# A fused attention and MLP kernel on one core: the second MLP product by seven sums in nine blocks, with the first product's split weights read back from DRAM

## The chip, the core and the metric

The kernel runs on one core of a Trainium2 chip. Five engines work side by side, each with its own in-order instruction queue: TensorE (PE; PEld is its weight load), VectorE (DVE), ScalarE (ACT), GpSimd (POOL) and SyncE (SP), which here issues every DMA. They wait for one another through semaphores. The metric is the device time of one execution in microseconds, the median of several.

## The reference, cut to what matters

```python
def _moe2_ref(x, U, V, w_ch1, w_ch2):      # second layer; the first has a layer norm in place of U, V
    xt = x.transpose(0, 2, 1)
    u = x + (xt @ U @ V).transpose(0, 2, 1)
    return u + np.maximum(u @ w_ch1, 0.0) @ w_ch2

x = attention(q, k, v, g_q, g_k)           # 4 x 12 heads x 448 x 64, with RMS norms
x = _moe_ref(x, g_ln, w_ch1, w_ch2)        # x: 4 x 448 x 768, w_ch1: 768 x 3072, w_ch2: 3072 x 768
x = _moe2_ref(x, U, V, w_ch1b, w_ch2b)
```

All data is fp32. Every product of the MLPs is done in three matmuls on split operands: each operand is cut into a rounded high part (`_hi`, made by ACT as a copy to fp32r) and the rest (`_lo`, made by DVE as a subtraction), and high x high, high x low and low x high are added in PSUM.

## The kernel before

After the attention (some 400 us) come four **stages**: two for the first MLP (batches 0 and 1, then 2 and 3) and two for the second. A stage has six **blocks** (`j`), each for 512 of the 3072 hidden columns. A block is two **groups** (`g`) of the first product, then the second product.

A group (`"G"`) computes a 2 x 2 block product with seven products instead of eight, by Winograd's sums (`P1` to `P7`, in the order `P1, P7, P6, P5, P2, P3, P4`). The two batches and the two halves of the 768 input columns are the two dimensions. Each of the seven takes 3 (chunks of 128) x 3 (split parts) = 9 matmuls of 448 columns. POOL makes the four weight sums (`weight_sum`), ACT and DVE split all seven weights (`weight_high`, `weight_low`, 384 wide) into a ring of eight slots, and DVE adds the products up (`combine`) to four tiles of the hidden layer, which ACT and DVE rectify and split (`hidden_high`, `hidden_low`).

The second product (`"M"`) is done plainly in all 24 blocks: twelve products of 12 matmuls each. Their weights are split 256 wide. After each pair DVE adds two banks of PSUM to the accumulator `acc` (`gather`).

The order is written out by hand. `prods` lists all products; TensorE runs them in that order, and every other engine walks the same list. At step n an engine does what tables put there (`high_at`, `low_at`, `sums_at`, `reload_at`): the high part of product n+4, the low part of product n+3, a weight sum some steps ahead. Since `combine(n)` and `gather(n)` wait for product n, DVE at step n is close behind TensorE. In stages 1 and 2 the low-rank mixing of the second MLP's input goes on beside the products, one item every 22 steps (`mixing`): in it TensorE waits four times for a low part `xs_lo` and once for `mix` of DVE, each written one step before. SP loads the raw weights, 768 KB at a time, into `w_raw0` and `w_raw1` by turns.

Of the kernel before, what the change touches and what calls it, by code (L numbers as in the profile page):

```python
# [5 lines left out]
F32 = mybir.dt.float32  # L6
# [23 lines left out]
def mixer_kernel(nc, qkv, q_t, g_qk2, g_ln, u_lr, v_lr, w1, w2, out_t):  # L30
# [26 lines left out]
    def j_no(q):  # L57
        return prods[q][1] * NJ + prods[q][2]
# [5 lines left out]
    for q, (kind, s, n, k) in enumerate(prods):  # L64
# [18 lines left out]
    for q in range(Q):  # L83
        kind, _, _, k = prods[q]
        if k == 0 or kind == "M" and k == 6:
            runs.append([])
        runs[-1].append(q)
        run_of.append(len(runs) - 1)
    high_at, low_at, sums_at, reload_at = {}, {}, {}, {}
    for r, run in enumerate(runs):  # L90
        for q in run:
            high_at.setdefault(q - 4, []).append(q)
            low_at.setdefault(q - 3, []).append(q)
        if prods[run[0]][0] == "G":
            for k, at in ((P5, -5), (P7, -5), (P6, -4), (P3, 0)):
                sums_at.setdefault(run[0] + at, []).append((r, k))
        reload_at.setdefault(run[-1] - 2, []).append(r)
    sum_no = {}
    for at in sorted(sums_at):
        for what in sums_at[at]:  # L100
            sum_no[what] = len(sum_no)
# [4 lines left out]
    def group_run_before(r):  # L106
        return next((n for n in range(r - 1, -1, -1) if prods[runs[n][0]][0] == "G"), None)

    RING = 8


    store_at = {}
# [35 lines left out]
    MIX_FROM, MIX_STEP, ITEMS = 4, 22, 2 * HC  # L148

    def mix_of(q):  # L150
# [3 lines left out]
        m, off = divmod(q - number["G", s, 0, 0] - MIX_FROM, MIX_STEP)  # L154
# [18 lines left out]
    with ExitStack() as ctx:  # L173
# [86 lines left out]
        w_in = [sem(f"w_in{i}") for i in range(2)]  # L260
        make_in = [[sem(f"make_in{c}_{n}") for n in range(4)] for c in range(HC)]
# [122 lines left out]
        def outs_done(s, j, d):  # L384
            return 12 * (s * NJ + j) + 2 * (d + 1)


        def read_out(eng, q, n=0):
            kind, s, j, k = prods[q]
            if kind == "M":  # L390
                eng.wait_ge(ev_done, outs_done(s, j, OUTS[k][0]) - 1 + n)
            elif k == P1:
                eng.wait_ge(p1_done, g_no(q) + 1)
            elif k == P2:
                eng.wait_ge(hlo_done, cut(g_no(q), C11))
            else:
                eng.wait_ge(comb_done, 5 * g_no(q) + COMB[k])


        def ended(q):  # L400
            return g_no(q) if 0 <= q < Q and prods[q][0] == "G" and prods[q][3] == P4 else None

        with nc.Block() as block:
            @block.sync
            def _(sp):
# [16 lines left out]
                def load_weights(r):  # L422
                    if r >= len(runs):
                        return
                    if r >= 2:
                        sp.wait_ge(wlo_done, runs[r - 2][-1] + 1)
                    kind, s, n, k = prods[runs[r][0]]
                    src = w1[s // 2, n].rearrange("p a c -> p (a c)") if kind == "G" else w2[s // 2, n, k // 6]
                    sp.dma_start(w_raw[r % 2][:].rearrange("p a c -> p (a c)"), src).then_inc(w_in[r % 2], 16)

                def load_made(s, c, n):
# [7 lines left out]
                    else:  # L439
# [6 lines left out]
                        if c == 2:  # L446
                            sp.wait_ge(hlo_done, 4 * NG * s)
# [34 lines left out]
                for what, n in seq:  # L482
# [17 lines left out]
                    if what != "step":  # L500
# [3 lines left out]
                        for r in reload_at.get(n, ()):  # L504
                            load_weights(r + 2)
# [759 lines left out]
```

## Time and profile before

| | |
|---|---|
| median of 3 runs | 1702.59 us (1702.48 to 1703.29) |
| the profiled execution | 1701.09 us |
| its span, first to last instruction | 1699.2 us, granted clock 1.000 |
| TensorE busy | 1660.1 us, 98% |
| DVE, ACT, POOL busy | 1093.7, 703.5, 484.7 us |
| moved by DMA | 149.29 MB, 88 GB/s on the mean |

Busy time of matmuls overlaps, as each is shown until its end while the next one has begun; the distance from one to the next is read from stretches of many. The same holds in part for DVE and ACT. A releaser is the instruction whose signal ended a wait.

### The profile page before, as it was taken

How to read it: one execution, taken by the hardware profiler on the slowest of the kernel's cores; microseconds unless marked ns; L12 is line 12 of the kernel's file. 1: busy time of each engine (PE TensorE's matmuls, PEld its weight loads, DVE VectorE, ACT ScalarE, POOL GpSimd, SP SyncE). 2: the span in 40 equal slices, each digit the busy share in tenths (PEclk: the TensorE clock that was granted, in tenths of full speed). 3: DMA queues.
4: the chain of work that ended last, by engine and by line, in shares of the span. 5: the costliest groups of instructions: out<-in, count | busy, mean ns of one | idle time of the engine just before them, and what ended most of it. 6: DMA issues, size and time to landing. Idle time of an engine off the chain costs nothing.

```text
span 1699.2 us, 27419 instructions
## 1 busy us (share of the span) xinstructions
PE 1660.1 (98%) x10040; PEld 1481.5 (87%) x10040; DVE 1093.7 (64%) x2072; ACT 703.5 (41%) x1648; POOL 484.7 (29%) x434
## 2 busy tenths in 40 slices
PE   9989988999999999999999999999999999999999
PEld 7766666688999999999999999999999999999998
DVE  6887788856455659665556496655554966455654
ACT  5778888843233324332233243323322432223321
POOL 5666777621101114211111142110111321111110
PEclk9999999999999999999999999999999999999999
DMA  4222334222121124422222145222211441111112
GB/s 123 77 77 83 94 109 126 67 97 65 62 80 62 56 73 156 146 78 78 78 78 76 42 168 177 77 65 90 80 51 66 165 172 50 62 57 57 56 56 84
DMA packets 54867, 149.29 MB, mean 88 GB/s; under 512 B 6000, under 2 KB 36848, under 8 KB 54736
## 3 DMA queue, kind: packets, MB, share of 16 engines
q1 hardware_dynamic: 54736, 147.55, 26.6%
q8 instruction: 82, 1.34, 0.3%
q14 instruction: 49, 0.40, 0.1%
HBM read 122.75 MB, written 24.77 MB: 87 GB/s over the span
## 4 chain that ended last, share of the span: by engine, by line
PE 81%; DVE 1%; ACT 1%; issue 0%; DVEq 0%; ACTq 0%
PE mm_ps L772 41%; PE mm_ps L762 36%; PE mm_ps L719 1%; PE sc_ps L784 1%; PE sc_ps L794 1%; PE sc_ps L706 1%; PE mm_ps L698 1%; PE sc_ps L740 0%; PE sc_ps L802 0%; ACT e_t L871 0%; DVE h_lo L1102 0%; PE sc_ps L728 0%; ACT e_nat L859 0%; DVE x_nat L1015 0%; DVE mm_ps L1036 0%
## 5 line engine op out<-in xcount | busy, mean ns | idle before, releaser
L772 PE MATMUL mm_ps<-h_hi,w_hi 128*128 128x448 f32 x1152 | 423.2, 367 | 0.0
L772 PE MATMUL mm_ps<-h_hi,w_lo 128*128 128x448 f32 x1152 | 421.1, 366 | 0.0
L772 PE MATMUL mm_ps<-h_lo,w_hi 128*128 128x448 f32 x1152 | 421.1, 366 | 0.0
L1135 DVE TENSOR_TENSOR acc<-mm_ps,acc 128x448 f32<-128x448 f32 x288 | 166.1, 618 | 362.8 <-PE mm_ps L772 362.8
L762 PE MATMUL mm_ps<-in_hi,w_hi 128*128 128x448 f32 x1008 | 371.4, 368 | 0.0
L762 PE MATMUL mm_ps<-in_hi,w_lo 128*128 128x448 f32 x1008 | 368.4, 365 | 0.0
L762 PE MATMUL mm_ps<-in_lo,w_hi 128*128 128x448 f32 x1008 | 368.3, 365 | 0.0
L909 ACT ACTIVATE w_hi<-w_raw 128x256 fp32r<-128x256 f32 (+1 forms) x480 | 204.6, 452 | 189.3 <-PE mm_ps L772 168.4
L772 PEld LDWEIGHTS mm_ps<-h_hi,w_lo 128*128 128x128 f32 x1152 | 216.4, 188 | 17.7
L772 PEld LDWEIGHTS mm_ps<-h_lo,w_hi 128*128 128x128 f32 x1152 | 216.5, 188 | 17.2
L772 PEld LDWEIGHTS mm_ps<-h_hi,w_hi 128*128 128x128 f32 x1152 | 216.4, 188 | 17.1
L1089 DVE TENSOR_TENSOR w_lo<-w_raw,w_hi 128x256 fp32r<-128x256 f32 (+1 forms) x480 | 228.9, 489 | 0.6 <-ACT w_hi L909 0.3
L943 ACT ACTIVATE h_hi<-ht 128x448 fp32r<-128x448 f32 x144 | 83.4, 579 | 289.1 <-DVE ht L1120 155.7
L762 PEld LDWEIGHTS mm_ps<-in_hi,w_lo 128*128 128x128 f32 x1008 | 189.3, 188 | 15.5
L762 PEld LDWEIGHTS mm_ps<-in_lo,w_hi 128*128 128x128 f32 x1008 | 189.5, 188 | 14.7
L762 PEld LDWEIGHTS mm_ps<-in_hi,w_hi 128*128 128x128 f32 x1008 | 189.4, 188 | 14.6
L623 POOL TENSOR_TENSOR w_s<-w_raw,w_s 128x384 f32<-128x384 f32 x48 | 50.8, 1058 | 510.4 <-DVE w_lo L1089 510.4
L623 POOL TENSOR_TENSOR w_s<-w_raw 128x384 f32<-128x384 f32 x48 | 56.9, 1186 | 476.4 <-DMA w_raw<-in_w 407.1
L859 ACT ACTIVATE e_nat<-mm_ps,nbias,rs 112x448 f32<-112x448 f32 x192 | 137.1, 722 | 12.6 <-DVE nbias L1042 12.3
L1102 DVE SCALAR_TENSOR_TENSOR h_lo<-ht,h_hi 128x448 fp32r<-128x448 f32 x144 | 109.0, 757 | 32.2 <-ACT h_hi L943 32.1
L909 ACT ACTIVATE w_hi<-w_s 128x384 fp32r<-128x384 f32 x144 | 73.9, 516 | 116.1 <-POOL w_s L623 68.7
L1036 DVE TENSOR_REDUCE mm_ps<-mm_ps 112x2 f32<-112x896 f32 x96 | 104.8, 1092 | 17.8 <-PE mm_ps L698 17.3
(105 smaller groups left out, 1960.1 us busy)
## 6 DMA issues: line engine op xcount, KB each, us to landing
w_raw<-in_w SPq DMA_DIRECT2D x96, 768.0 KB, 4.4
qk<-in_qkv SPq DMA_DIRECT2D x23, 448.0 KB, 4.2
acc<-xres SPq DMA_DIRECT2D x6, 1344.0 KB, 9.4
qt_raw<-in_q_t SPq DMA_DIRECT2D x24, 224.0 KB, 3.1
v<-in_qkv SPq DMA_DIRECT2D x24, 224.0 KB, 2.6
xnrm<-st_n SPq DMA_DIRECT2D x24, 224.0 KB, 2.0
xres<-acc SPq DMA_DIRECT2D x24, 224.0 KB, 2.2
xa<-xres SPq DMA_DIRECT2D x24, 224.0 KB, 2.7
```

The costliest lines, as they stand in the source:

```text
L623: nc.gpsimd.tensor_tensor(out, in0, in1, op).then_inc(sum_done, 1)
L698: last = nc.tensor.matmul(mm_ps[:TP, 2 * (n % 2) + h, :S], a[rows, t % 2, i * TP:(i + 1) * TP], b[rows, t % 2], start=a is q_hi and b is k ...
L706: last = nc.tensor.transpose(to[:TP, c * TP:(c + 1) * TP], e_nat[:, n % 3, h, c * TP:(c + 1) * TP], ident[:TP, :TP])
L762: last = nc.tensor.matmul(bank(q), w[a][:, c * P:(c + 1) * P], x[:, k, c], start=k not in ONTO and c == 0 and p == 0, stop=c == HC - 1 and ...
L772: last = nc.tensor.matmul(bank(q, b), w[a][:, c * P:(c + 1) * P], x[:, half, 2 * c + b], start=half == 0 and c == 0 and p == 0, stop=half ...
L859: nc.scalar.activation(e_nat[:, n % 3, h], mm_ps[:TP, 2 * (n % 2) + h, :S], ACT.Exp, bias=nbias[:, n % 2, h:h + 1], scale=rs[:, t % 2, 0, ...
L909: nc.scalar.activation(w_hi[:, q % RING, :width(q)], weights(q), ACT.Copy).then_inc(whi_done, 1)
L943: nc.scalar.activation(h_hi[:, g % 2, h], src, ACT.Relu).then_inc(hhi_done, 1)
L1036: nc.vector.reduce_max(nmax(n), mm_ps[:TP, 2 * (n % 2):2 * (n % 2) + 2, :S], axis=AX, negate=True).then_inc(max_done, 1)
L1089: nc.vector.tensor_tensor(w_lo[:, q % RING, :w], weights(q), w_hi[:, q % RING, :w].bitcast(F32), ALU.subtract).then_inc(wlo_done, 1)
L1102: nc.vector.scalar_tensor_tensor(h_lo[:, g % 2, h], src, 0.0, h_hi[:, g % 2, h].bitcast(F32), ALU.max, ALU.subtract).then_inc(hlo_done, 1)
L1135: nc.vector.tensor_tensor(acc[:, b, d], bank(q, b), acc[:, b, d], ALU.add).then_inc(ev_done, 1)
```

## The change

In nine blocks (blocks 1 to 4 of stage 1 and 1 to 5 of stage 3) the second product too is done by seven sums (`"S"`): per block 7 x 3 products, one for each of `P1, P5, P6, P3, P7, P2, P4` and each of three chunks `d` of 128 output columns, with 2 x 3 = 6 matmuls each. Now the two groups of a block are the inner dimension. This needs sums of the second weights (POOL, 12 per block, 256 wide), sums of the hidden tiles (POOL, 8 per block, 448 wide, `hidden_sum`), the rectified tiles kept (`hidden_relu`, ACT, 8), and 14 tiles split for the seven products (`form_high`, ACT, and `form_low`, DVE). DVE adds one bank to `acc` after each of the 21 products.

The room for this comes from the first product's weights. In stages 0 and 2 each split weight of blocks 1 to 5 is also written to DRAM by SP (`store_split`, 70 per stage, high and low part together, 384 KB). In stages 1 and 3, which use the same weights, these blocks do no sums and no splits for the first product: SP loads the split weights straight into the ring, seven products ahead (`load_split`). The mixing items of stage 1 come every 26 steps instead of 22.

```diff
+BY_SUMS = (P1, P5, P6, P3, P7, P2, P4)
+SUMMED_ONTO = {P6: P1, P7: P6, P4: P7, P3: P5}
+ADDED_TO = {P1: (0, 0), P5: (1, 1), P6: (1, 0), P3: (1, 0), P7: (1, 1), P2: (0, 0), P4: (0, 1)}
...
+    def by_sums(s, j):
+        return s % 2 == 1 and FIRST_KEPT <= j and (s == STAGES - 1 or j < NJ - 1)
...
-            prods += [("M", s, j, n) for n in range(len(OUTS))]
+            if by_sums(s, j):
+                prods += [("S", s, j, (k, d)) for k in BY_SUMS for d in range(HC)]
+            else:
+                prods += [("M", s, j, n) for n in range(len(OUTS))]
...
+        if kept(q):
+            fetch_at.setdefault(q - RING + 1, []).append(q)
...
+        high_at.setdefault(q - (5 if kind == "S" else 4), []).append(q)
+        low_at.setdefault(q - (4 if kind == "S" else 3), []).append(q)
...
+        if kind == "S" and k[0] in (P5, P7, P6, P3):
+            sums_at.setdefault(q - {P5: 9, P7: 8, P6: 6, P3: 6}[k[0]], []).append(q)
...
+            g1, m0 = number["G", s, 2 * j + 1, P1], number["S", s, j, (P1, 0)]
+            for k, m, sub, cut in (
+                    (P1, 0, None, g1 - 2), (P1, 1, None, g1), (P5, 0, g1 - 1, g1 + 1), (P5, 1, g1, g1 + 2),
+                    (P6, 1, g1 + 4, g1 + 5), (P3, 1, None, g1 + 6), (P6, 0, g1 + 6, m0), (P3, 0, None, m0 + 1),
+                    (P7, 1, m0 + 1, m0 + 4), (P7, 0, m0 + 2, m0 + 5), (P2, 0, None, m0 + 7), (P2, 1, None, m0 + 8),
+                    (P4, 1, m0 + 7, m0 + 11), (P4, 0, m0 + 8, m0 + 12)):
...
-    MIX_FROM, MIX_STEP, ITEMS = 4, 22, 2 * HC
+    MIX_FROM, MIX_STEP, ITEMS = 4, {1: 26, 2: 22}, 2 * HC
...
+        def slot_free(eng, q):
+            wait(eng, prod_done, q - RING + 1)
+            if q >= RING and stored(q - RING):
+                eng.wait_ge(kept_out[q % RING], 16 * store_no[q - RING])
...
+                def load_split(q):
+                    _, s, g, k = prods[q]
+                    old = number["G", s - 1, g, k]
+                    slot_free(sp, q)
+                    sp.wait_ge(kept_out[old % RING], 16 * store_no[old])
+                    sp.dma_start(w_hl[:, q % RING].rearrange("p a c -> p (a c)").bitcast(F32), w_kept[s // 2, g, k]
+                                 ).then_inc(kept_in[q % RING], 16)
...
+                def form_low(s, j, k, m):
+                    dve.wait_ge(hhi_done, cut_no["f", s, j, k, m])
+                    nc.vector.tensor_tensor(form(h_lo, k, m), form_tile(s, j, k, m), form(h_hi, k, m).bitcast(F32),
+                                            ALU.subtract).then_inc(hlo_done, 1)
...
+                    if kind == "S":
+                        b, d = ADDED_TO[k[0]][0], HC * ADDED_TO[k[0]][1] + k[1]
+                        dve.wait_ge(prod_done, q + 1)
+                        dve.wait_ge(ev_done, added_before[q])
+                        nc.vector.tensor_tensor(acc[:, b, d], bank(q), acc[:, b, d], ALU.add).then_inc(ev_done, 1)
+                        return
```

In the table of the 14 forms `g1` is the first product of the block's second group and `m0` the first product of the second product; `sub` is POOL's step for the sum and `cut` the step at which ACT and DVE split it.

**DVE at the start of the second product, in the last stage.** Before, `w_lo` are low parts of the weights, `h_lo` of the hidden tiles, `acc` the additions of two finished banks:

```order
L1102 SCALAR_TENSOR_TENSOR h_lo<-ht,h_hi 128x448
L1089 TENSOR_TENSOR w_lo<-w_raw0,w_hi 128x256 x2
L1089 TENSOR_TENSOR w_lo<-w_raw1,w_hi 128x256
L1135 TENSOR_TENSOR acc<-mm_ps,acc 128x448 x2
L1089 TENSOR_TENSOR w_lo<-w_raw1,w_hi 128x256
L1135 TENSOR_TENSOR acc<-mm_ps,acc 128x448 x2
```

Now, from the last step of the second group (`ht` is its last `combine`) on, with high and low parts of weights in one tile `w_hl`:

```order
L1338 TENSOR_TENSOR w_hl<-w_s,w_hl 128x256
L1356 TENSOR_TENSOR h_lo<-make_b,h_hi 128x448
L1381 TENSOR_TENSOR ht<-mm_ps,ht 128x448
L1338 TENSOR_TENSOR w_hl<-w_s,w_hl 128x256
L1356 TENSOR_TENSOR h_lo<-make_a,h_hi 128x448
L1389 TENSOR_TENSOR acc<-mm_ps,acc 128x448
L1338 TENSOR_TENSOR w_hl<-w_s,w_hl 128x256
L1356 TENSOR_TENSOR h_lo<-make_b,h_hi 128x448
L1389 TENSOR_TENSOR acc<-mm_ps,acc 128x448
```

Forms are now cut between the weights' low parts and the additions, and each product has its addition.

**POOL over one block of the last stage.** Before, four weight sums for each of the two groups:

```order
L623 TENSOR_TENSOR w_s2<-w_raw1,w_s2 128x384
L623 TENSOR_TENSOR w_s1<-w_raw0 128x384
L623 TENSOR_TENSOR w_raw0<-w_raw0 128x384
L623 TENSOR_TENSOR w_s2<-w_s1,w_raw0 128x384
L623 TENSOR_TENSOR w_s2<-w_raw0,w_s2 128x384
```

Now `w_s` and `w_raw1` take the second product's weight sums, and `make_a` the sums of the hidden tiles:

```order
L791 TENSOR_TENSOR w_s<-w_raw1 128x256 x3
L835 TENSOR_TENSOR make_a<-make_b,make_a 128x448 x2
L791 TENSOR_TENSOR w_s<-w_s,w_raw0 128x256 x2
L835 TENSOR_TENSOR make_a<-make_b,make_a 128x448
L791 TENSOR_TENSOR w_s<-w_s,w_raw0 128x256
L835 TENSOR_TENSOR make_a<-make_b,make_a 128x448
L791 TENSOR_TENSOR w_s<-w_raw0,w_s 128x256 x2
L791 TENSOR_TENSOR w_raw1<-w_raw0,w_raw1 128x256
L791 TENSOR_TENSOR w_s<-w_raw0,w_s 128x256
L791 TENSOR_TENSOR w_raw1<-w_raw0,w_raw1 128x256 x2
L835 TENSOR_TENSOR make_a<-make_b,make_a 128x448 x2
```

Two more sums of hidden tiles stand ahead of these. From the second operation of the second row on, all stand in the last step before the second product and in its first nine steps.

## Rows read from the trace of the kernel before

**Rows 1.** The page's part 1: busy us (share of span) x instructions

```profile
PE 1660.1 (98%) x10040; PEld 1481.5 (87%) x10040; DVE 1093.7 (64%) x2072; ACT 703.5 (41%) x1648; POOL 484.7 (29%) x434
```

**Rows 2.** Stretches: from:to, us, busy of PE, PEld, DVE, ACT, POOL, PEclk, DMA share, GB/s

```profile
1060.00:1380.00 320.00, 319.94 (x1608) 295.26 (x1607) 201.04 (x374) 104.96 (x244) 64.49 (x57) 1.00 0.27 91
1380.00:1690.00 310.00, 310.00 (x1532) 287.33 (x1531) 168.66 (x316) 89.41 (x200) 41.64 (x40) 1.00 0.19 66
```

**Rows 3.** The chain that ended last, in order of time: start us, us, what

```profile
1392.20 29.19 PE mm_ps L772 x144
1421.38 25.53 PE mm_ps L762 x126
...
1665.80 29.20 PE mm_ps L772 x144
```

**Rows 4.** DVE's groups by shape: count | busy us, mean ns | idle before

```profile
L1135 DVE TENSOR_TENSOR acc<-mm_ps,acc 128x448 f32<-128x448 f32 x288 | 166.1, 618 | 362.8 <-PE mm_ps L772 362.8
L1089 DVE TENSOR_TENSOR w_lo<-w_raw,w_hi 128x256 fp32r<-128x256 f32 x288 | 124.3, 447 | 0.2
L1102 DVE SCALAR_TENSOR_TENSOR h_lo<-ht,h_hi 128x448 fp32r<-128x448 f32 x144 | 109.0, 757 | 32.2 <-ACT h_hi L943 32.1
L1089 DVE TENSOR_TENSOR w_lo<-w_s,w_hi 128x384 fp32r<-128x384 f32 x144 | 93.2, 647 | 0.1
L1141 DVE TENSOR_TENSOR xs_lo<-sc_ps,xs_hi 112x256 fp32r<-112x256 f32 x48 | 19.9, 414 | 0.0
```

**Rows 5.** DVE over time in a second product: start us, us, what

```profile
1394.05 1.09 DVE L1089 TENSOR_TENSOR w_lo<-w_raw,w_hi 128x256 fp32r<-128x256 f32 x3
1401.97 1.16 DVE L1135 TENSOR_TENSOR acc<-mm_ps,acc 128x448 f32<-128x448 f32 x2 [6.83 <-PE mm_ps L772]
```

**Rows 6.** ACT over time in a group of stage 3

```profile
1374.71 0.58 ACT L943 ACTIVATE h_hi<-ht 128x448 fp32r<-128x448 f32 x1 [1.95 <-DVE ht L1120]
1375.20 0.51 ACT L909 ACTIVATE w_hi<-w_s 128x384 fp32r<-128x384 f32 x1
```

**Rows 7.** DVE over time while POOL works

```profile
1348.31 1.14 DVE L1135 TENSOR_TENSOR acc<-mm_ps,acc 128x448 f32<-128x448 f32 x2
...
1355.49 1.44 DVE L1095 TENSOR_TENSOR in_lo<-make_b,in_hi 128x448 fp32r<-128x448 f32 x1
1356.85 1.24 DVE L1089 TENSOR_TENSOR w_lo<-w_raw,w_hi 128x256 fp32r<-128x256 f32 x1
1358.01 1.44 DVE L1095 TENSOR_TENSOR in_lo<-ht,in_hi 128x448 fp32r<-128x448 f32 x1
```

**Rows 8.** POOL over the same time

```profile
1348.56 1.16 POOL L601 TENSOR_TENSOR make_b<-make_b 128x448 f32<-128x448 f32 x1 [0.65 <-DVE in_lo L1095]
...
1355.04 1.40 POOL L623 TENSOR_TENSOR w_s<-w_raw 128x384 f32<-128x384 f32 x1
1356.59 1.22 POOL L623 TENSOR_TENSOR w_raw<-w_raw 128x384 f32<-128x384 f32 x1
1357.77 1.21 POOL L623 TENSOR_TENSOR w_s<-w_s,w_raw 128x384 f32<-128x384 f32 x1
```

**Rows 9.** POOL's groups by shape

```profile
L623 POOL TENSOR_TENSOR w_s<-w_s,w_raw 128x384 f32<-128x384 f32 x48 | 49.6, 1034 | 1.2 <-issue 1.2
L601 POOL TENSOR_TENSOR make_b<-make_b 128x448 f32<-128x448 f32 x12 | 14.4, 1200 | 5.7 <-DVE in_lo L1095 5.3
```

**Rows 10.** A stretch of 2 us in which two loads of 1344 KB run (columns as in rows 2)

```profile
1382.00:1384.00 2.00, 2.00 (x12) 1.85 (x11) 1.14 (x3) 1.42 (x4) 0.00 (x0) 1.00 1.06 382
```

**Rows 11.** DMA issues: count, KB each, median us from issue to landing

```profile
w_raw<-in_w SPq DMA_DIRECT2D x96, 768.0 KB, 4.4
xres<-acc SPq DMA_DIRECT2D x24, 224.0 KB, 2.2
```

**Rows 12.** Waits of TensorE's weight loads: us in total, times, longest

```profile
PEld sc_ps L784 <- DVE xs_lo L1141: 1.6, 5, 0.4
```

More of the change, by code:

```diff
@@ L83, in mixer_kernel @@
     for q in range(Q):
[L84 to L97, printed above, removed]
+        kind, s, n, k = prods[q]
@@ new lines, in mixer_kernel @@
+        if kind == "S":
+            if k == (P1, 0):
+                runs += [[], []]
+            run_of.append(len(runs) - (2 if k[0] in (P1, P2) else 1))
+        else:
+            if (k == 0 and not kept(q)) or kind == "M" and k == 6:
+                runs.append([])
+            run_of.append(None if kept(q) else len(runs) - 1)
+        if not kept(q):
+            runs[run_of[q]].append(q)
+    high_at, low_at, sums_at, load_at, fetch_at = {}, {}, {}, {}, {}
+    split_no, store_no, fetch_no, slot_stores, slot_fetches = {}, {}, {}, [0] * RING, [0] * RING
@@ new lines, in mixer_kernel @@
+    for at in sums_at:
+        if prods[sums_at[at][0]][0] == "G":
+            sums_at[at].sort(key=lambda q: (P5, P7, P6, P3).index(prods[q][3]))
+    for r, run in enumerate(runs[2:], 2):
+        kind, s, n, k = prods[run[0]]
+        if kind != "G" and s % 2 == 1 and n >= FIRST_KEPT:
+            at = number["G", s, 2 * n, P4 if run[0] in (number.get(("S", s, n, (P5, 0))), number.get(("M", s, n, 6))) else P5]
+        else:
+            at = runs[r - 2][-1] - 2
+        load_at.setdefault(at, []).append(r)
@@ L98, in mixer_kernel, with sums_before @@
     sum_no = {}
     for at in sorted(sums_at):
-        for what in sums_at[at]:
-            sum_no[what] = len(sum_no)
+        for q in sums_at[at]:
+            sum_no[q] = len(sum_no) + 1
     def product_of(r, k):
         return runs[r][ORDER.index(k)]
[L106 to L112, printed above, removed]
-    for s in range(STAGES):
-        for d in range(DC):
-            store_at[number["M", s, NJ - 1, OUTS.index((d, 1))] + 2] = s, d
+    def sums_before(q):
+        _, s, n, _ = prods[q]
+        first = number["S", s, n, (P1, 0)] if prods[q][0] == "S" else number["G", s, n, P1]
+        return next((x for x in range(first - 1, -1, -1) if x in sum_no
+                     and (prods[x][3] if prods[x][0] == "G" else prods[x][3][0]) == P3), None)
@@ L118, in mixer_kernel @@
+    relu_no, sub_no, cut_no = {}, {}, {}
+    for ats, nos in ((relu_at, relu_no), (sub_at, sub_no), (cut_at, cut_no)):
+        for at in sorted(ats):
+            for what in ats[at]:
+                nos[what] = len(nos) + 1
     N = NP_ * NI
@@ L764, in product @@
                                                         stop=c == HC - 1 and p == 2, skip_group_check=k in ONTO)
+                    elif kind == "S":
+                        k, d = k
+                        if d == 0:
+                            for m in range(2):
+                                cut(pe, "f", s, n, k, m)
+                        for m in range(2):
+                            for p, (a, x) in enumerate(((0, h_hi), (0, h_lo), (1, h_hi))):
+                                last = nc.tensor.matmul(bank(q), w[a][:, m * P:(m + 1) * P], form(x, k, m),
+                                                        start=k not in SUMMED_ONTO and m == 0 and p == 0,
+                                                        stop=m == 1 and p == 2, skip_group_check=k in SUMMED_ONTO)
                     else:
```

333 lines of the change are left out of this document (248 added, 85 removed).

## The prediction

> **What bounds the kernel now.** I read the busy shares first: TensorE 98%, DVE 64% [rows 1]. Then stretches of the product stages: TensorE is busy for all of 320 and all of 310 us, at the full granted clock of 1.00 (2.4 GHz) [rows 2]. Then the chain of waits in order of time, which in the last stage is TensorE alone: 126 matmuls of a block's two groups in 25.53 us, 144 of its second product in 29.19 us, with no gap between them [rows 3]. So a matmul of 448 columns costs 25.53 / 126 = 0.2026 us, and a block 54.72 us. TensorE never waits here, so any matmul less is worth its 0.203 us, as long as the other engines keep up. Whether they do decides this change.
>
> **What goes from TensorE.** A second product by sums has 7 x 3 x 6 = 126 matmuls for 144, so 18 x 0.2027 = 3.65 us less in each of nine blocks: -32.8 us. A product of it lasts 6 x 0.2027 = 1.22 us; a product of a group stays at 1.82 us and a plain one at 2.43 us. At the end one addition stands behind the last product for two: -0.5 us (0.54, below). Stages 0 and 2 keep their matmuls.
>
> **What leaves DVE, ACT and POOL.** In these blocks' groups eight sums of 1.03 us on POOL and 14 splits of 384 columns on each of ACT and DVE go [rows 4, 9]. TensorE never waited for them, so this gives nothing by itself.
>
> **What comes, and its price.** DVE's rate: three low parts of 256 columns take 1.09 us and two additions of 448 take 1.16 us, so one follows another after 0.34 and 0.54 us [rows 5]. An addition begins 0.04 us after its product (the product's end is 1392.20 + 48 x 0.2027 = 1401.93) [rows 3, 5]. ACT: 0.58 us for 448 columns, the next begins after 0.49 us [rows 6]. POOL: 1.03 us for 384 columns, 1.20 for 448 [rows 9]; for 256 there is no row.
>
> Beside POOL, DVE is slower: the additions, which read PSUM and one SBUF tile, still take 1.14 us for two next to a POOL operation. But an operation with two SBUF inputs that alone takes some 0.62 us takes 1.44, and a low part of 256 takes 1.24 for 0.41 [rows 7, 8]. Over the kernel the low parts of hidden tiles average 757 ns for that reason, and those of the weight sums 647 [rows 4]. Those operations and POOL's take turns. In the dense stretch DVE's ends are 1356.93, 1358.09 and 1359.45: a turn of POOL (384 wide) and a DVE one of 256 lasts 1.16 us, with one of 448 1.36 us. Less DVE's own 0.34 and 0.54 that leaves POOL a hold of 0.83 us. By width I take 0.55 us for 256 and 0.97 for 448. From above, the bound is POOL's whole duration: 1.20, and 1.03 x 256/384 = 0.69. From below it is nothing, if operations fall beside additions.
>
> Now count from the start of the second product (time 0; its products are 0 to 20). The low part of product 12 must be there at 12 x 1.22 = 14.6 us, so DVE must have issued it by 14.45. Between -0.3 (the last group's `combine` for P3 at -1.2, its rectifying 0.6, POOL's start) and then, the turns must hold: POOL's nine weight sums (9 x 0.55 = 4.9) and five tile sums (5 x 0.97 = 4.9), all queued ahead of it or in turn with it; nine low parts of weights (9 x 0.34 = 3.1) and six of forms (6 x 0.54 = 3.2). That is 16.1 us into 14.75: 1.3 us too much. Going through the steps one by one in queue order gives 0.4 us on top, where POOL waits for a split and DVE for ACT's high part (the form of P6 at 2.9 us). Lateness before product 10 is 0.35 us and before product 12 1.2 us, with 0.15 behind: **1.7 us per block**. Before product 9 DVE stays inside the four products (4.9 us) that it works ahead. After product 13 no POOL work is left, a step costs DVE 0.88 us of 1.22, and it catches up. Ends: 0 and, with POOL's whole durations (9 x 0.69 + 5 x 1.20 + 6.3 = 18.5 us into 14.75, which swallows the gaps), 3.7 us.
>
> Stage 3 has five such blocks: +8.5 us (0 to 18.5).
>
> In stage 1 the mixing takes away the cover. TensorE waits for an `xs_lo` that DVE makes only one step before. Until now that was 1.6 us in 5 waits, of 48 such operations [rows 12, 4]. In the sums stretch DVE is behind by more than a step. By the table of items (one every 26 products) such waits fall thus: block 1 at products 3, 6, 9; block 3 at 5, 8, 11; block 4 at 2, 5, 8; block 2 has only an item's last two additions at product 0. Take block 1. At step 2 DVE has issued, since -0.05: the form of P3 (after POOL's hold, 0.67), `combine`, a low part, the form of P6 (2.9, ACT), an addition (4.1), a low part after POOL's next hold (4.8), a form and an addition (5.9). `xs_lo` arrives at 6.4, TensorE wants it at 3.65: 2.75 us. The same count gives 0.9 at product 6 and 1.9 at product 9, 5.6 in all, and the lateness at product 12 is then covered. Block 3: 2.5 + 1.6 + 1.4 = 5.5. Block 4: 2.2 + 0.7 + 1.9 = 4.8. Block 2: 1.7 and half of two additions, 2.3. Together **+18.2 us** (4 to 24, the latter with whole durations).
>
> **DMA** I cost at nothing. A load of 384 KB may start seven products ahead: 8.5 us over the sums, 12.7 us in a group. 768 KB landed in 4.4 us, 224 KB in 2.2 [rows 11], so some 3 us here. The rate is the point: between product 14 and the second group 14 x 0.39 + 2 x 0.79 = 7.1 MB must come in 32 us, 221 GB/s, where 382 were moved in a full stretch [rows 10]. The stores of stages 0 and 2 (0.39 MB per 1.82 us, 216 GB/s) must land before ACT reuses the slot, about 9 us after the split. Even the 4.4 us of a transfer twice as large would fit twice. Ends: 0 and +2 us.
>
> **Sum**, against the profiled execution: 1701.1 - 32.8 - 0.5 + 8.5 + 18.2 = 1694.5 us. The median of the runs is 1.5 us above that execution, so I say **1696 us**.
>
> On the hold there is a rule in the Trainium skill, "SBUF — State Buffer", section "SBUF: two separate sides": a DVE operation with two SBUF inputs and a GpSimd operation exclude each other, and whichever starts first keeps the shared port pair for the whole instruction. The trace agrees that they exclude each other, but shows 0.83 us of POOL's 1.03 in a turn. By the rule to the letter the holds are the upper ones of my range; the third rival below gives what comes of that.
>
> **Rivals.**
> (1) *The cover holds.* TensorE is four products behind DVE's splits, and POOL's turns may fall beside the 21 additions, which don't block. For it: additions are half of DVE's work there. Against it: the turns alone need 16.1 us of 14.75, and mixing is bound to one step. No lateness at all gives 1701.1 - 33.3 + 1.5 = 1669 us; half of the lateness 1682.
> (2) *The change does less than it says since weights come late.* If loads ran at half of row 10's rate, 190 GB/s, 7.1 MB would take 37 us, 5 us too late in nine blocks: 1696 + 45 = 1741 us. Against it: full stretches at 380 GB/s, one queue with nothing else in stage 3.
> (3) *DVE and POOL's turns outweigh the matmuls: slower than before.* With whole durations as holds stage 3 pays 5 x 3.7 = 18.5, and in stage 1 the same counts give 7.3 + 4.0 + 7.4 + 5.7 = 24.4. Together 42.9 against 33.3 gained: 1701.1 + 9.6 + 1.5 = 1712 us. For it: the low parts' mean of 757 ns shows how often they collide, and steps wait on each other across four engines. Against it: the turns measured. It decides from a hold of about 0.91 us for the 384-wide operation on, where the lateness passes 33.3 us.
>
> **How the numbers follow.** The forecast (1685 to 1707) 0.52, rival (1) (below 1685) 0.24, rival (3) 0.15, rival (2) 0.05, something not seen 0.04. A measurement of this kernel can tell about 0.2% (3.4 us) from no change. The forecast holds 0.36 below 1699.2, 0.14 within 3.4 us of the old time and 0.02 above. Rival (1) adds 0.24 to faster; rival (3) 0.14 to slower and 0.01 to no change; rival (2) 0.05 to slower; the unseen 0.01 to faster and no change each and 0.02 to slower. So 0.61, 0.16 and 0.23. The range goes from 1671 (little lateness) to 1713 (whole holds in nine blocks) and leaves out rival (2) and the ends.
>
> **What the profile after would show.** Right: 10040 - 162 = 9878 matmuls; blocks of stage 3 of 51.07 us plus 1 to 2.5 us; TensorE's waits on low parts of weights near products 10 to 13; DVE's two-input operations at 1.2 us and more there; waits on `xs_lo` of 1 to 3 us in stage 1, ten or so. Wrong: stage 3 blocks of 51.1 us flat (rival 1), waits of TensorE on the loads of kept weights (rival 2), more than 3.65 us of waits in a stage 3 block (rival 3). The forecast fails above all if a POOL operation of 256 columns isn't as long as I scaled it.

## The result, and the profile after

The changed kernel takes 1716.66 us (median of 4 runs, 1715.11 to 1720.20); the kernel before took 1702.53 beside it (4 runs). The ratio is 1.0087, 95% interval 1.0074 to 1.0100: 14 us slower. The forecast was 1696 us, faster; the range (1671 to 1713) does not hold the time. The profiled execution took 1716.06 us. This is the page's first part, which answers to [rows 1]:

```profile
PE 1645.6 (96%) x9878; PEld 1453.1 (85%) x9878; DVE 1159.5 (68%) x2148; ACT 735.3 (43%) x1715; POOL 586.6 (34%) x534
```

The 162 matmuls are gone (10040 to 9878). They should take 32.8 us from TensorE's busy time, and only 14.5 went. The time by stage stands in stretches: stages 1, 2 and 3 of the changed kernel, then its fourth second product by sums in stage 3 (columns as in [rows 2]):

```profile
682.67:1040.52 357.85, 339.01 (x1657) 305.70 (x1656) 239.70 (x424) 123.70 (x288) 106.63 (x100) 0.99 0.44 146
1040.52:1385.40 344.88, 343.95 (x1729) 316.84 (x1728) 214.87 (x402) 115.45 (x269) 68.15 (x60) 1.00 0.52 176
...
1574.03:1602.69 28.66, 26.60 (x127) 23.27 (x126) 26.53 (x47) 10.19 (x26) 14.24 (x14) 1.00 0.22 72
```

and the same of the kernel before, whose last row is a plain second product:

```profile
678.98:1022.82 343.84, 343.77 (x1729) 316.93 (x1728) 214.24 (x400) 113.64 (x268) 67.19 (x60) 1.00 0.29 96
1022.82:1366.50 343.68, 343.62 (x1729) 316.92 (x1728) 214.07 (x400) 113.66 (x268) 67.15 (x60) 1.00 0.29 96
1556.19:1585.38 29.19, 29.19 (x145) 27.05 (x144) 11.63 (x25) 6.33 (x14) 4.02 (x4) 1.00 0.17 55
```

- Everything ahead of stage 1: 3.7 us more (the stage starts at 682.67 for 678.98): 1.4 in the first 460 us, 2.3 in stage 0's last block.
- Stage 1: 357.85 for 343.84, 14.0 more. With 4 x 3.65 us saved it should be 329.2, so 28.6 us were lost in four blocks.
- Stage 2: 1.2 more.
- Stage 3 to the end: 3.8 us less. Its groups still take 25.5 us, and each second product by sums 28.66 for an ideal of 126 x 0.2027 = 25.54. All five lose 3.1 us. Only 2.06 of them are idle time of TensorE (28.66 - 26.60), in three waits: each wait costs some 0.35 us more than the idle time shown for it. DVE is busy 26.5 of 28.66 us, where a plain product had it busy for 11.6 of 29.19.

What TensorE waits for in stage 1 (engine, line, releaser: us in total, times, longest); before, it had 0.07 us idle there in all:

```profile
PE sc_ps L1011 <- DVE xs_lo L1404: 12.6, 6, 3.0
PE sc_ps L1029 <- DVE mix L1408: 2.7, 2, 2.0
PE mm_ps L989 <- DVE w_hl L1338: 2.2, 4, 0.8
PE sc_ps L1021 <- DMA xa<-xres: 1.2, 2, 0.9
```

and in the stage 3 product of 1574.03, TensorE over time:

```profile
1585.83 0.47 PE L989 MATMUL mm_ps<-h_hi,w_hl 128*128 128x448 f32 x1 [0.70 <-DVE w_hl L1338]
1587.80 0.47 PE L989 MATMUL mm_ps<-h_hi,w_hl 128*128 128x448 f32 x1 [0.48 <-DVE w_hl L1338]
1591.45 0.47 PE L989 MATMUL mm_ps<-h_hi,w_hl 128*128 128x448 f32 x1 [0.88 <-DVE w_hl L1338]
```

These are products 9, 10 and 12. DVE at the head of that stretch (start, us, what, and in brackets the idle time before with its releaser):

```profile
1574.14 1.21 DVE L1356 TENSOR_TENSOR h_lo<-make_b,h_hi 128x448 fp32r<-128x448 f32 x1 [0.78 <-ACT h_hi L1193]
...
1577.06 1.59 DVE L1356 TENSOR_TENSOR h_lo<-make_a,h_hi 128x448 fp32r<-128x448 f32 x1 [0.82 <-ACT h_hi L1193]
1578.58 0.61 DVE L1389 TENSOR_TENSOR acc<-mm_ps,acc 128x448 f32<-128x448 f32 x1
...
1581.40 0.84 DVE L1338 TENSOR_TENSOR w_hl<-w_s,w_hl 128x256 fp32r<-128x256 f32 x1
...
1583.80 1.11 DVE L1356 TENSOR_TENSOR h_lo<-make_a,h_hi 128x448 fp32r<-128x448 f32 x1 [0.67 <-ACT h_hi L1193]
...
1585.70 1.15 DVE L1356 TENSOR_TENSOR h_lo<-make_a,h_hi 128x448 fp32r<-128x448 f32 x1
...
1588.20 0.83 DVE L1338 TENSOR_TENSOR w_hl<-w_s,w_hl 128x256 fp32r<-128x256 f32 x1
1588.96 1.57 DVE L1356 TENSOR_TENSOR h_lo<-make_b,h_hi 128x448 fp32r<-128x448 f32 x1
...
1590.99 0.41 DVE L1338 TENSOR_TENSOR w_hl<-w_raw,w_hl 128x256 fp32r<-128x256 f32 x1
```

and POOL beside it:

```profile
1574.83 1.12 POOL L791 TENSOR_TENSOR w_s<-w_s,w_raw 128x256 f32<-128x256 f32 x1
1576.32 0.74 POOL L791 TENSOR_TENSOR w_s<-w_s,w_raw 128x256 f32<-128x256 f32 x1 [0.36 <-DVE w_hl L1338]
1577.01 1.16 POOL L835 TENSOR_TENSOR make_a<-make_b,make_a 128x448 f32<-128x448 f32 x1
```

POOL's tile sum for P7 started 0.05 us before DVE's low part of P6's form, which alone takes 0.62 us and took 1.59. The last row of DVE is product 12's low part of weights. It began 16.96 us after the stretch, and with its 0.34 us DVE was through with it at 17.3. The prediction wanted that by 14.45 and counted 1.3 + 0.4 us of lateness, so 16.15.

### The profile page after: what moved, and what is told of

Its sections match the earlier page's. It is cut to its first block, busy times and chain, and to the rows that moved or that the text cites. A ratio compares the mean times of both kernels' runs of the same rounds, so it can differ in the third digit from the quotient of the medians.

```text
span 1714.3 us, 28105 instructions
## 1 busy us (share of the span) xinstructions
PE 1645.6 (96%) x9878; PEld 1453.1 (85%) x9878; DVE 1159.5 (68%) x2148; ACT 735.3 (43%) x1715; POOL 586.6 (34%) x534
## 4 chain that ended last, share of the span: by engine, by line
PE 64%; DVE 7%; issue 5%; DMA 3%; POOL 2%; ACT 2%; SPq 0%; DVEq 0%; ACTq 0%; POOLq 0%
PE mm_ps L979 27%; PE mm_ps L999 26%; PE mm_ps L989 7%; DVE h_lo L1356 2%; DMA w_raw<-in_w 2%; POOL w_s L791 1%; DVE acc L1389 1%; ACT h_hi L1193 1%; POOL make_a L835 1%; DMA w_kept<-w_hl 1%; DVE w_hl L1338 1%; PE mm_ps L933 1%; PE sc_ps L1011 1%; PE sc_ps L920 1%; PE mm_ps L912 1%
## 5 line engine op out<-in xcount | busy, mean ns | idle before, releaser
L979 PE MATMUL mm_ps<-in_hi,w_hl 128*128 128x448 f32 x2016 | 586.9, 367 | 2.5 <-DVE ht L1377 2.3
L999 PE MATMUL mm_ps<-h_hi,w_hl 128*128 128x448 f32 x1440 | 416.6, 367 | 0.0
L979 PEld LDWEIGHTS mm_ps<-in_hi,w_hl 128*128 128x128 f32 x2016 | 378.6, 188 | 33.7 <-issue 3.5
L979 PE MATMUL mm_ps<-in_lo,w_hl 128*128 128x448 f32 x1008 | 368.3, 365 | 0.0
L999 PEld LDWEIGHTS mm_ps<-h_hi,w_hl 128*128 128x128 f32 x1440 | 270.4, 188 | 22.2
L999 PE MATMUL mm_ps<-h_lo,w_hl 128*128 128x448 f32 x720 | 263.3, 366 | 0.0
L989 PE MATMUL mm_ps<-h_hi,w_hl 128*128 128x448 f32 x756 | 230.2, 376 | 12.4 <-DVE w_hl L1338 12.4
L1135 ACT ACTIVATE w_hl<-w_raw 128x256 fp32r<-128x256 f32 (+1 forms) x400 | 167.1, 439 | 129.9 <-PE mm_ps L999 77.9
L979 PEld LDWEIGHTS mm_ps<-in_lo,w_hl 128*128 128x128 f32 x1008 | 189.5, 188 | 14.8
L1338 DVE TENSOR_TENSOR w_hl<-w_raw,w_hl 128x256 fp32r<-128x256 f32 (+1 forms) x400 | 187.5, 477 | 5.8 <-ACT w_hl L1135 5.6
L989 PEld LDWEIGHTS mm_ps<-h_hi,w_hl 128*128 128x128 f32 x756 | 144.3, 191 | 34.1 <-DVE w_hl L1338 22.7
L999 PEld LDWEIGHTS mm_ps<-h_lo,w_hl 128*128 128x128 f32 x720 | 135.3, 188 | 10.9
L989 PE MATMUL mm_ps<-h_lo,w_hl 128*128 128x448 f32 x378 | 139.7, 370 | 0.0
```

What stands on the lines that cost most here:

```text
L979: last = nc.tensor.matmul(bank(q), w[a][:, c * P:(c + 1) * P], x[:, k, c], start=k not in ONTO and c == 0 and p == 0, stop=c == HC - 1 and ...
L989: last = nc.tensor.matmul(bank(q), w[a][:, m * P:(m + 1) * P], form(x, k, m), start=k not in SUMMED_ONTO and m == 0 and p == 0, stop=m == ...
L999: last = nc.tensor.matmul(bank(q, b), w[a][:, c * P:(c + 1) * P], x[:, half, 2 * c + b], start=half == 0 and c == 0 and p == 0, stop=half ...
L1135: nc.scalar.activation(w_hi[:, q % RING, :width(q)], weights(q), ACT.Copy).then_inc(whi_done, 1)
L1338: nc.vector.tensor_tensor(w_lo[:, q % RING, :w], weights(q), w_hi[:, q % RING, :w].bitcast(F32), ALU.subtract).then_inc(wlo_done, 1)
```

## The experiments

Where only one profiled run was made, its execution is compared with 1716.06 us of the changed kernel, and above all the stages of both. "Stretch" is a second product by sums.

**Narrow sums.** Tile sums of POOL 2 columns wide (the values of the summed tiles are then not computed):

```
-nc.gpsimd.tensor_tensor(sub_tile(k, m), in0, in1, ALU.subtract)
+nc.gpsimd.tensor_tensor(sub_tile(k, m)[:, :2], in0[:, :2], in1[:, :2], ALU.subtract)
```

> POOL's eight sums of hidden tiles per block are made on 2 columns instead of 448 (the rest of these tiles holds old data, so the output is another). Theory A (POOL's operations and DVE's two-input ones take turns, and that makes DVE late): five of these sums stand ahead of product 12, about 5 us of turns, so the sums stretch of a stage 3 block shrinks from 28.66 us to 26 or less than 27, and the kernel from 1716.7 to about 1697. Theory B (DVE and ACT have too much work of their own in the order in which it is written, POOL doesn't matter): the stretch stays within 0.5 us of 28.66. Theory C (stores and loads of kept weights): stays too.

1681.93 us, 15 less than theory A had it. Stage 3's stretches take 25.54 us: no loss, where A left up to 1.5. Stage 1 takes 342.8, so 13.5 us of its 28.6 are left. The same form of low part in stage 3, now:

```profile
1549.36 0.94 DVE L1356 TENSOR_TENSOR h_lo<-make_b,h_hi 128x448 fp32r<-128x448 f32 x1 [0.78 <-ACT h_hi L1193]
...
1552.01 0.63 DVE L1356 TENSOR_TENSOR h_lo<-make_a,h_hi 128x448 fp32r<-128x448 f32 x1 [0.84 <-ACT h_hi L1193]
```

It still waits 0.8 us for ACT, but takes 0.63 for 1.59: these waits alone make nothing late. The next has the weight sums of the second product 2 columns wide as well:

> As the run before, and the twelve weight sums per block by sums too on 2 columns instead of 256 (output another). Theory A: no lateness is left in stage 3, its sums stretch takes 25.6 us (126 x 0.2027 = 25.54), the blocks 51.1 us; in stage 1 waits on xs_lo remain where DVE's own order binds, half of now, so the kernel takes about 1683. Theory B: the stretch stays above 28 us. Theory C: the same as B in stage 3, and stages 0 and 2 unchanged in both.

1679.43 us; stretches of stage 3 again 25.54, stage 1 338.7. Weight sums cost nothing in stage 3 once the tile sums are short, and 4 us in stage 1. 9.5 us of stage 1 stay.

**Working further ahead.** `high_at`, `low_at` and `sums_at` of the stretches one product earlier:

```
-high_at.setdefault(q - (5 if kind == "S" else 4), [])
+high_at.setdefault(q - (6 if kind == "S" else 4), [])
-sums_at.setdefault(q - {P5: 9, P7: 8, P6: 6, P3: 6}[k[0]], [])
+sums_at.setdefault(q - {P5: 10, P7: 9, P6: 7, P3: 7}[k[0]], [])
```

> In the sums stretch the splits are made one product earlier (ACT 6 ahead, DVE 5 ahead) and the weight sums too. Theory A and B: the cover of four products grows by one, 1.22 us, so a stage 3 block loses 3.1 - 1.2 = 1.9 us, its stretch takes 27.5 us; stage 1 gains less since waits on xs_lo bind; kernel about 1708. Theory C: no change.

Slower: 1721.72 us, ratio 1.0117 (1.0101 to 1.0134). The stretches do shrink, to 27.3 to 27.8 us, but the groups ahead grow from 25.5 to 26.7 to 27.7, in four of the five blocks, with a wait that was 2.3 us in all before (first row: the changed kernel, whole span):

```profile
PE mm_ps L979 <- DVE ht L1377: 2.3, 2, 1.5
```

```profile
PE mm_ps L979 <- DVE ht L1377: 5.1, 6, 1.9
```

P5's weight sums now stand on POOL ahead of the tile sum of P5 and wait there, up to 4.4 us, and the tile sum waits with them. That they wait for the load of raw weights is my reading of the order; the trace names no releaser. The lateness moved, and stage 1's waits on `xs_lo` rose to 16.1 us.

**P7's weight sums seven products earlier** (`P7: 8` becomes `P7: 15`):

> The three weight sums of P7 are moved from steps 4 to 6 of the sums stretch to the last three steps of the second group, where POOL is nearly idle. Theory A: 3 x 0.7 = 2.1 us of turns less before product 12, so stage 3's stretch takes about 27 us in place of 28.66, kernel about 1705. Theory B: no change in the stretch (within 0.3 us). Theory C: no change.

1713.23 us (1707.83 to 1713.66), ratio 1.0058 (1.0038 to 1.0077): a gain of 3.4 us. The first two stretches take 28.08 us, so 0.6 are won of the 1.6 that theory A had. The next two take 29.47 and 28.67; a piece at half the clock stands in the first of them (last section). Weight sums are the small part, as the narrow ones showed.

**Sums that read nothing.** Tile sums replaced by memsets of the same tile (a constant stands there for the sums), 8 of 56 columns:

> Each of POOL's eight sums of hidden tiles per block is replaced by eight memsets of 56 columns (output another), which keep POOL as long as the sum did (some 1.1 us) but read no SBUF. Theory A1 (it is the turns: DVE's two-input operations can't run while POOL reads SBUF): the sums stretch of a stage 3 block falls to 25.5 to 26 us, as with the narrow sums. Theory A2 (it is the chain: rectify, sum on POOL, high part, low part, each waiting for the one before, and in-order queues behind them): the sums take as long as before, so the stretch stays at 28 us or more.

1685.91 us, stretches 25.54 us, but eight memsets took 0.70 us together for 1.15 of a sum. So with 14 of 32 columns:

> The changed kernel with each tile sum on GpSimd replaced by 14 memsets of 32 columns, which read no SBUF and should take about as long as a sum (8 memsets of 56 columns took 0.70 us, 14 then some 1.2). Theory A1 (the loss of stage 3 is from turns: two engines that read SBUF hold each other up): the stretches of sums stay at 25.5 to 26 us, as with the short memsets. Rival A2 (the loss is from the chain, GpSimd's own time before the form can be cut): they go back to 27.5 to 28.7 us.

1694.53 us. They took 0.90, less than expected, 78% of a sum:

```profile
1558.96 0.90 POOL L836 MEMSET make_a<- 128x32 f32 x14 [2.82 <-ACT make_b L1183]
...
1561.67 0.90 POOL L836 MEMSET make_a<- 128x32 f32 x14
```

The stretches take 26.04 us, and TensorE is busy for all of the one shown (first row of the next fence; its matmuls have a pitch of 26.04 / 126 = 0.2067 us in that whole part of the run, in groups too, see below). Most of the duration is back and none of the loss. So the loss of stage 3 comes from the turns. As the memsets are still a fifth shorter, a small part for the chain's length isn't excluded.

```profile
1559.33:1585.37 26.04, 26.04 (x127) 23.65 (x126) 23.25 (x47) 10.17 (x26) 12.00 (x74) 1.00 0.27 82
```

**Spreading the forms.** P7's, P2's and P4's tiles later, into the half where DVE had room:

```
-(P7, 1, m0 + 1, m0 + 4), (P7, 0, m0 + 2, m0 + 5), (P2, 0, None, m0 + 7), (P2, 1, None, m0 + 8),
-(P4, 1, m0 + 7, m0 + 11), (P4, 0, m0 + 8, m0 + 12)
+(P7, 1, m0 + 5, m0 + 7), (P7, 0, m0 + 6, m0 + 8), (P2, 0, None, m0 + 10), (P2, 1, None, m0 + 11),
+(P4, 1, m0 + 11, m0 + 13), (P4, 0, m0 + 12, m0 + 14)
```

> Only the table of steps is changed: the tile sums for P7 four steps later (split three later), those for P4 four steps later (split two later), the splits for P2 three later. Nothing but P6's sum stands in the first four steps. Theory A1: the turns of POOL come after product 12 or beside additions; lateness in stage 3 falls from 3.1 to about 1 us per block (stretch 26.5 us), kernel about 1702. Theory A2: the chain of P6 is as it was, of which the first 1 us of lateness comes; stretch 27.5 us. A loss would mean that ACT's waits for later sums block the weights' high parts.

1703.29 us (1701.23 to 1706.84, 10 runs), ratio to before 1.0007 (0.9997 to 1.0016): 13 us better than the changed kernel, with the same work. The stretches take 27.59 us, which is the number of theory A2 and not the 26.5 of A1, but not for A2's reason: what is left is another wait, for the second form of P7:

```profile
1530.92 0.44 PE L989 MATMUL mm_ps<-h_hi,w_hl 128*128 128x448 f32 x1 [1.37 <-DVE h_lo L1356]
```

P7's tile sums stand behind six more weight sums in POOL's queue than before and end too late. Hence the next: P7's sums at m0 + 3 and + 4, cut at + 6 and + 7; P2's cut at + 8, + 9; P4's at + 9, + 10 and + 11, + 12; P7's weight sums at q - 15; and in stage 1 the mixing's steps every four products in place of three, TensorE two steps behind the others in place of one.

**The wider mixing alone** had been run for itself, with POOL's sums as in the changed kernel:

> The changed kernel with stage 1's mixing spread wider: its sub-steps every 4 products instead of 3, TensorE's matmuls two steps behind DVE's part instead of one, an item every 27 steps. If the one-step waits on xs_lo make a part of stage 1's lateness by themselves, stage 1 gets shorter by 5 to 8 us (TensorE's waits on xs_lo, 12.6 and on mix 2.7 us, fall below 5) and stage 3 stays; kernel about 1710. If they only show a lateness that would cost the same behind them, stage 1 changes by less than 2 us.

1711.60 us; stage 1 takes 354.5, 3.3 less, not the 5 to 8 expected. Waits on `xs_lo` go from 12.6 to 9.8 and new ones on `xa` come to 5.8. Then both:

> Order of work of the changed kernel with four edits: the tile sums of P7 two products later than in the changed kernel and two earlier than in the spread order, those of P4 two later, the weight sums of P7 seven products earlier, and the wider mixing of stage 1. Theory A (time is lost to turns of VectorE and GpSimd just before the forms are due, so it is won back by moving GpSimd's sums to where VectorE has room): the sums stretches of stage 3 take 25.5 to 26.5 us instead of 28.66 (spread order: 27.59, with one wait of 1.37 us for the second form of P7, which goes here because GpSimd is free sooner), stage 1 gains a further 3 us from the mixing: 1695 to 1701 us in all. Rival B (GpSimd's total work, not its place, sets the loss): stretches stay at 27.5 us or more, 1702 or more.

1697.84 us (1696.39 to 1703.35, 8 runs), ratio 0.9978 (0.9967 to 0.9988): faster than the kernel before. The first four stretches of stage 3 take 26.9, 26.9, 27.5 and 27.6 us, more than theory A's 26.5; stage 1 takes 347.5, still 3.7 more than without any sums.

**Sums in the last stage alone** (`by_sums` true for s = 3 only; stage 2 stores, stage 3 loads; stages 0 and 1 as in the kernel before), with the same table and P7's weight sums at q - 15:

> The second product by sums in the last stage's five blocks alone; stage 1 keeps the plain product and its own splits, stages 0 and 1 store and load nothing; P7's and P4's sums placed as in the kernel sent beside it. Theory A (the loss sits in stage 1, where VectorE has the mixing besides; each stretch there saves 3.65 us and costs 7): five blocks save 5 x 18 x 0.2027 = 18.2 us and cost 0 to 2 us each: 1684 to 1694 us (ratio to before 0.989 to 0.995). Rival (the stores and loads and GpSimd's work cost the same wherever they stand, 28.6/4 = 7 us per block): not under 1702.

1696.02 us (1692.88 to 1697.39), ratio 0.9961 (0.9947 to 0.9975), 2 us above the expected range. Stage 1 is back at 343.6 us. P7's cut at m0 + 6 stood on ACT behind a copy that waits for POOL, and DVE waited 1.55 us for it, so one product earlier:

```
-(P7, 1, m0 + 3, m0 + 6), (P7, 0, m0 + 4, m0 + 7)
+(P7, 1, m0 + 3, m0 + 5), (P7, 0, m0 + 4, m0 + 6)
```

> Sums in the last stage alone as before, and the two cuts of P7's forms one product earlier on ScalarE, so that they stand ahead of a weight copy that waits for GpSimd. In the run with the later cuts VectorE waited 1.55 us for ScalarE there and TensorE 0.54 us after it. If that is the rest of the loss, the stretches go from 26.9 to 27.5 us to 25.6 to 26.3 and the median to 1690 to 1694 us; if the cuts now hold up ScalarE's copies of P3's weights instead, it stays at 1695 to 1697 or gets worse.

1692.64 us (1691.29 to 1693.05, 5 runs), ratio 0.9943 (0.9930 to 0.9955): the best version, 10 us better than the kernel before and 24 than the changed one. The time is as expected, the place isn't: stretches still take 26.8 to 27.4 us, with one wait in each, and stage 3 of the profiled execution is no shorter than that of the version before (323.6 us for 323.1). So the runs don't show what gave most of the 3.4 us between the two medians. The head of the stretch is what the later tile sums of P7 have mended: the form of P6 meets no sum and takes 0.63 us for the 1.59 of 1577.06 above.

```profile
PE mm_ps L989 <- DVE w_hl L1338: 5.2, 5, 1.3
```

```profile
1451.92 0.63 DVE L1356 TENSOR_TENSOR h_lo<-make_a,h_hi 128x448 fp32r<-128x448 f32 x1 [0.82 <-ACT h_hi L1193]
...
1455.61 1.32 POOL L835 TENSOR_TENSOR make_a<-make_b,make_a 128x448 f32<-128x448 f32 x1
```

**Kept weights without sums** (`by_sums` false everywhere; stores and loads stay; mixing step 22), once profiled and once timed:

> Split weights are stored in stages 0 and 2 and loaded in stages 1 and 3 as in the changed kernel, but all second products are the plain ones (mixing every 22 steps). Theory C1 (stores cost something where they meet the loads at a stage's end, loads cost nothing): stages 1 and 3 as before, stage 0's last block 2 us and stage 2's last block 1 us longer, kernel about 1705.5. Theory C2 (loads disturb too): more than 1708.

> Stores and loads of the first product's split weights kept, no sums in any second product. One profiled run took 1710.25 us, with about 10 us in matmuls that took 0.2067 instead of 0.2027 us at full granted clock. If that is a passing condition of a run and not of the kernel, the median lies at 1702.6 + 1.5 to 3 = 1704 to 1706 us. If keeping the weights in DRAM itself costs it (the prediction had 0 to 2 us), the median stays at 1709 or more.

The single run gave 1710.25 us, with matmuls of 0.2067 us through stage 3. Timed, the median is 1704.20 (1702.68 to 1712.32, 10 runs), ratio 1.0018 (1.0007 to 1.0029). So the kept weights cost 2.0 us by the medians and 3.1 by the ratio (1.2 to 4.9), and the 10 us of slow matmuls come in some runs of one kernel and not in others. In the timed kernel's trace stages 0, 1 and 2 are 1.0, 1.4 and 0.5 us longer than before, most of it in the last block of each. Stage 0's last group waits nowhere in the two versions with sums in the last stage alone, which store nothing there.

**Narrow sums and wider mixing together**, to see what stage 1's last 9.5 us are:

> The changed kernel with GpSimd's tile sums and weight sums of the second product 2 columns wide, and with the mixing of stage 1 spread wider. With narrow sums alone stage 1 took 338.7 us, 9.5 more than 343.84 - 14.6 = 329.2. Theory C (what is left of stage 1's loss is the mixing: its VectorE subtractions stand in a denser queue and TensorE waits for them): stage 1 takes 331 to 335 us. Rival D (it is VectorE's own added cuts and adds, whatever the mixing does): 337.5 us or more.

1672.93 us; stage 1 takes 332.2 us, 3.0 over its ideal (329.56 us of it busy). No wait on `xs_lo` or on weights is left there, only this:

```profile
PE sc_ps L1027 <- DMA xa<-xres: 2.6, 3, 1.3
```

So 6.5 of the 9.5 us come from the mixing's tight steps while DVE has its added work; in the kernel before, the same steps cost nothing. That completes the count of stage 1's 28.6 us: 15.1 go with the tile sums, 4.0 with the weight sums, 6.5 with the tight steps, and 3.0 stay, of which 2.6 are the waits on `xa`.

## Why the prediction was wrong

Against the profiled executions the forecast was 1694.5 us and 1716.06 came, 21.6 us more. By its steps:

- **Matmuls.** 162 fewer, and groups and plain products at 0.2027 us: right. Without POOL's tile sums, each stretch of stage 3 took the 25.54 us worked out.
- **Stage 3, "1.7 us per block": failed in size.** 3.1 were lost in each, 7.1 us more in all (the tail gave 0.6 back). The places were nearly right (forecast: before products 10 and 12; found: 9, 10 and 12), and so was the length of a hold: 1.59 us are 0.62 + 0.97. The sum of turns, "16.1 us into 14.75", was wrong in its terms. From 1573.36 to 1591.33 DVE's queue holds 6.3 us of low parts (the count's 3.1 + 3.2), 4.4 us of holds, 4.9 us for nine additions (9 x 0.54) and 2.3 us of waits on ACT (0.78 + 0.82 + 0.67). The count had 9.8 us of holds, as if each of POOL's 14 operations held DVE once; seven did. It left the additions out, since they don't block POOL; but they take DVE's own time. And it had 0.4 us for waits. Too much and too little nearly cancelled, so that the sum came within 1.4 us was luck in part. At 3.0 us the count let DVE's form go first and POOL was 0.05 us earlier, which cost DVE 1.0 us; that this one meeting makes the difference is not shown. Experiments show that the tile sums carry the whole loss and the weight sums by themselves none; the prediction had put as much on these (4.9 us of turns) as on those.
- **Stage 1, +18.2 us: failed, the largest part.** 28.6 us were lost, 10.4 more. TensorE's idle time there came to 18.8 us, nearly the forecast, but not at its places. By block it is 5.6, 5.2, 4.4 and 3.2 us, and 0.5 in groups, for 5.6, 2.3, 5.5 and 4.8. The first wait of an item was well counted: 2.69 us for 2.75 in block 1, 2.63 for 2.5 in block 3, 2.56 for 2.2 in block 4. Later ones were often shorter (0.75 and 0.95 for 1.6 and 1.4 in block 3), two fell on the item's last split `mix` (2.05 and 0.61 for 1.9 each), and two of 0.9 and 0.7 didn't come. Block 2 was the gap: the next item's first step stands there at product 14, where the count had none:

```profile
854.66 0.39 PE L1011 MATMUL sc_ps<-xs_hi,u_st 112*128 112x256 f32 x1 [3.05 <-DVE xs_lo L1404]
```

  The other step that failed is that a wait was priced at its own length. It costs more. Behind such waits TensorE was slow: here are stretches of the changed kernel after the wait of 2.69 us and after that of 3.05:

```profile
774.00:777.40 3.40, 3.38 (x11) 3.12 (x12) 1.62 (x4) 1.72 (x6) 3.40 (x4) 0.53 0.00 0
777.40:780.00 2.60, 2.60 (x13) 2.22 (x13) 2.60 (x7) 0.89 (x2) 1.77 (x3) 0.95 0.00 0
855.00:860.00 5.00, 5.00 (x20) 4.51 (x19) 2.63 (x6) 0.69 (x2) 0.00 (x0) 0.66 0.23 79
```

  The granted clock is at its lower level, 1.2 GHz, for 3.4 us, and matmuls follow after 0.375 us. Each such piece costs about 1.5 us (3.4 us hold 9 matmuls for 17); stage 1 has three, 4.6 us. The other 5 us of longer busy time fit what a wait costs beyond its idle time: by the 0.35 us of stage 3, an estimate, 16 waits cost 5.6. In the kernel before, TensorE is at the full clock from 650 us to the last matmul.
- **DMA, "nothing, 0 to +2".** By itself the keeping of weights costs 2.0 us by the medians, the upper end, and 3.1 by the ratio. Loads of 384 KB landed in 4.0 us, stores took 6.5, for 3 assumed:

```profile
w_kept<-w_hl SPq DMA_DIRECT2D x140, 384.0 KB, 6.5
w_hl<-w_kept SPq DMA_DIRECT2D x140, 384.0 KB, 4.0
```

  The step that failed is "must land before ACT reuses the slot, about 9 us after the split. Even the 4.4 us of a transfer twice as large would fit twice". In the last block of stage 0 the next stage's input is loaded beside the stores. Eleven stores took 7.9 us there (first row), ACT waited for two of them, and TensorE 1.46 us behind it:

```profile
w_kept<-w_hl SPq DMA_DIRECT2D x11, 384.0 KB, 7.9
```

```profile
643.14 0.53 ACT L1135 ACTIVATE w_hl<-w_s 128x384 fp32r<-128x384 f32 x1 [2.48 <-DMA w_kept<-w_hl]
647.35 0.42 ACT L1135 ACTIVATE w_hl<-w_raw 128x256 fp32r<-128x256 f32 x1 [1.90 <-DMA w_kept<-w_hl]
```

  That group is 1.8 us longer, and the last one of stage 2, with a wait of 0.86 us, 1.1. The rest of the 3.7 us ahead of stage 1 is a half-clock piece at 115 us (1.4), which other versions have or lack with no cause that I found, and slow matmuls in one block (29.76 us for 29.19).
- **Rivals.** The third, that turns outweigh the matmuls, is what came about: 1712 us with every hold at POOL's whole duration. Its sign was right and its reason wasn't: the holds are not longer than assumed and fall on DVE less often; DVE's own additions, its waits on ACT and the price of each wait of TensorE came on top. Its sign in the profile, more than 3.65 us of waits in a stage 3 block, did not show (2.06). By the rule of the Trainium skill cited above ("SBUF — State Buffer", "SBUF: two separate sides") the engine that starts first keeps the ports for its whole instruction. At 1577.01 the trace agrees on who goes first, and the 0.97 us of waiting are 84% of POOL's 1.16.
  The chances (0.61 for faster) trusted a count of 16 us of turns in 14.75 to some tenths, over four engines that wait on each other.

## What to carry to other kernels

When matmuls go, ask what the engines that feed TensorE can do in the time that is left: here DVE's work went from 11.6 to 26.5 us in a stretch that was to last 25.5, so each turn lost at its head reached TensorE. Before giving up such a change, spread the two-input SBUF operations of DVE and POOL over the stretch and drop it where another task is tied to DVE with one step of slack: the same sums, placed so and used in five blocks for nine, turned +0.9% into -0.6%. Count an in-order queue with all of its own operations, also those that nobody blocks, and price a wait of TensorE above its own length: here 0.35 us more each, and 1.5 more where the clock fell behind it.

## What the runs showed of the hardware

- After three of TensorE's four longest waits in stage 1 (2.69, 3.05 and 2.56 us, not 2.63), its clock was at 1.2 GHz for 3.4 us; its waits of 0.5 to 0.9 us in stage 3 had no such piece behind them. Shorter ones can have one: with P7's weight sums early, each stretch of stage 3 has two waits, of 1.1 to 1.2 and some 0.87 us, and in one of the five the clock was at 1.2 GHz for 3.4 us around the second (from 1583.92 on). With the work one product further ahead, two pieces of stage 1 lasted 6.8 us.
- Matmuls of 448 columns come at one of two pitches, both at a granted clock of 1.00. A plain product of 144, first in the run of the best version, then with kept weights alone:

```profile
1393.12:1422.88 29.76, 29.76 (x146) 27.03 (x144) 10.23 (x22) 3.17 (x8) 0.00 (x0) 1.00 0.30 93
```

```profile
1395.82:1425.01 29.19, 29.19 (x145) 27.05 (x144) 10.23 (x22) 3.17 (x8) 0.00 (x0) 1.00 0.30 93
```

  That is 0.2067 and 0.2027 us each, 2%. The slower one lasts from one block to a whole stage and shows in some runs of a kernel and not in others. In two traces it sets in right behind a wait of TensorE: in the best version at that of 1333.53 us (0.17 us, 0.2027 before it and 0.2067 behind it), ending at the wait of 1463.34; with kept weights alone, in the profiled run of 1710.25 us, at that of 1336.30 (0.31 us), lasting to the end, as no further wait comes. Other waits changed nothing (that of 1352.50 in the changed kernel), and what decides it is not shown. A single run can be some 10 us long for it, which is why the kept weights were timed again, and as the keeping brings such waits, these runs may be part of its price.
- A POOL sum of 256 columns takes 0.74 us alone and 0.92 to 1.12 in turns with DVE; memsets of 128x32 take 0.064 us each in a row.
